# Convolution and two gated layers in fp32: other slots for the next tile's transposes and taps, and the next load ahead of the store

**Profile.** How to read it: one execution, slowest core, us unless ns; L and a number is a source line. 1 busy time by engine, 2 the same in 40 slices (tenths; PEclk the granted TensorE clock), 3 DMA queues, 4 the chain that set the end, 5 groups by cost and what they waited for, 6 DMA issues and landing times.

```text
span 2373.8 us, 57021 instructions
## 1 busy us (share of the span) xinstructions
PE 2286.3 (96%) x19470; PEld 1997.7 (84%) x19470; DVE 1851.5 (78%) x2509; ACT 1705.8 (72%) x2836; POOL 1468.8 (62%) x1059
## 2 busy tenths in 40 slices
PE   5899999999999999999999999999999999999998
PEld 4789798888889888888898888998788988888886
DVE  8688877888877888777888778887778887788853
ACT  5876777766777667777667777677776677776674
POOL 6766666566566666566666665665666666656664
PEclk9999999999999999999999999999999999999999
DMA  4100000000000000000000000000000000000001
GB/s 109 37 8 15 0 13 13 13 13 7 7 13 13 13 13 0 13 13 13 13 9 4 13 13 13 13 0 13 13 13 13 12 1 13 13 13 13 2 7 21
DMA packets 208238, 32.94 MB, mean 14 GB/s; under 512 B 203088, under 2 KB 207184, under 8 KB 208208
## 3 DMA queue, kind: packets, MB, share of 16 engines
q1 hardware_dynamic: 208208, 32.53, 7.8%
HBM read 19.92 MB, written 12.58 MB: 14 GB/s over the span
## 4 chain that ended last, share of the span: by engine, by line
PE 44%; issue 22%; DVE 19%; POOL 9%; ACT 4%; DVEq 1%; POOLq 0%; SPq 0%; DMA 0%; ACTq 0%
PE h_ps L374 18%; PE acc L381 16%; PE acc_tail L388 11%; POOL g_lo L794 9%; DVE in_ftail L687 6%; DVE gate L642 5%; DVE in_f L687 4%; DVE in_f L683 1%; DVE in_tail L700 1%; ACT in_tail L558 1%; DVE in_ftail L651 1%; ACT in_hi L552 1%; ACT in_twin L555 1%; ACT pre L525 1%; ACT g_hi L540 0%
## 5 line engine op out<-in xcount | busy, mean ns | idle before, releaser
L794 POOL TENSOR_TENSOR g_lo<-gate,g_hi 128x512 fp32r<-128x512 f32 x1024 | 1428.9, 1417 | 857.1 <-ACT g_hi L540 855.7
L381 PE MATMUL acc<-g_hi,wout 64*128 64x512 f32 x4096 | 1429.9, 389 | 1.7 <-POOL g_lo L794 1.7
L374 PE MATMUL h_ps<-in_hi,win_hi 64*128 64x512 f32 x2048 | 808.3, 395 | 60.8 <-DVE in_tail L700 46.5
L540 ACT ACTIVATE g_hi<-gate 128x512 fp32r<-128x512 f32 x1024 | 613.7, 631 | 326.4 <-DVE gate L642 275.6
L381 PEld LDWEIGHTS acc<-g_hi,wout 64*128 64x128 f32 x4096 | 756.2, 185 | 66.4 <-issue 3.1
L388 PE MATMUL acc_tail<-g_lo,wout 64*128 64x512 f32 x2048 | 807.4, 394 | 0.0
L388 PE MATMUL acc_tail<-g_hi,wout 64*128 64x512 f32 x2048 | 805.6, 393 | 0.0
L374 PE MATMUL h_ps<-in_lo,win_hi 64*128 64x512 f32 x2048 | 803.2, 392 | 0.0
L374 PE MATMUL h_ps<-in_hi,win_lo 64*128 64x512 f32 x2048 | 800.3, 391 | 0.0
L381 PE MATMUL acc<-g_lo,wout 64*128 64x512 f32 x2048 | 800.2, 391 | 0.0
L374 PE MATMUL h_ps<-in_tail,wtail_hi 64*128 64x512 f32 x2048 | 798.1, 390 | 0.0
(11 more groups left out here) (72 smaller groups left out, 2359.3 us busy)
## 6 DMA issues: line engine op xcount, KB each, us to landing
x_in<-in_x SPq DMA_DIRECT2D x128, 64.0 KB, 2.2
out_dram<-o_blk SPq DMA_DIRECT2D x128, 64.0 KB, 1.8
blk_tail<-in_x SPq DMA_DIRECT2D x64, 64.0 KB, 2.2
out_dram<-blk_tail SPq DMA_DIRECT2D x64, 64.0 KB, 1.8
stage<-in_moe_w_out SPq DMA_DIRECT2D x6, 384.0 KB, 3.3
stage<-in_moe_w_in SPq DMA_DIRECT2D x3, 512.0 KB, 3.5
stage<-in_moe_w_in SPq DMA_DIRECT2D x6, 256.0 KB, 4.3
gate<-in_moe_w_out SPq DMA_DIRECT2D x2, 384.0 KB, 11.0
```

The source lines that it names most:

```text
L374: return pe.matmul(chunk_of(h_ps, q, half), w, x, start=start, stop=stop)
L381: return pe.matmul(acc[pair][:, :], wout[layer][rows, 2 * q + half, cols], g[rows, :], start=start, stop=stop)
L540: act.activation(chunk_of(g_hi, q, half), chunk_of(gate, q, half), ACT.Copy).then_inc(ghi_ready, 1)
L794: pool.tensor_tensor(chunk_of(g_lo, q, half), chunk_of(gate, q, half), chunk_of(g_hi, q, half).bitcast(F32), ALU.subtract).then_inc(glo_re ...
```

**Timings so far.**

| | before |
|---|---|
| median of 3 runs | 2375.68 us (2374.58 to 2376.42) |
| the profiled execution's own time | 2375.52 us |
| its span | 2373.8 us |
| TensorE products | 2286.3 us (96%), 19470 instructions |
| TensorE weight loads | 1997.7 us (84%) |
| VectorE | 1851.5 us (78%), 2509 |
| ScalarE | 1705.8 us (72%), 2836 |
| GpSimd | 1468.8 us (62%), 1059 |
| granted clock, mean | 0.997 |
| DMA | 32.94 MB, mean 14 GB/s |

**Task.**

```python
w = softmax(weight)                              # 8 heads x 7 taps
x = sum_k w[head, k] * x_pad[:, s + k, head]     # x: 4 x 4096 x 192, 6 zeros in front
h = x @ moe_w_in                                 # 192 -> 2048
x = (h * cos(h)) @ moe_w_out                     # 2048 -> 192
h = x @ moe2_w_in
out = (h * clip(h + 3, 0, 6) / 6) @ moe2_w_out
```

**Modification.** The convolution of a tile is spread over both phases ahead of its use. The transposes of x for tile k+2 stand at the end of the layer-2 phase, behind the result's; the halo goes to slot 0 of the following layer-1 phase, four taps to its slots 1, 4, 6 and 7, and the other ten to slots 0 to 4 of the layer-2 phase; the split is in slot 5 instead of 6. In the first phase the taps stay two a slot, and its split stays in slot 6. The load of x for tile k+2 is queued ahead of the store of tile k-2; the last two turns of the loop are unrolled. The products that TensorE does before the first phase are now 84 of 64 rows instead of 10 of 128 rows, and start two taps earlier.

```diff
-WARM_STEP = 9
+WARM_STEP = 7
+WARM_SERIES = 8
...
-        SPLIT_SLOT = SLOTS - 2
+        SPLIT_SLOT = SLOTS - 3
         TURN_SLOT = SLOTS - 1
+        CONV_FIRST = [4, 4, 6, 8, 10, 12, 14, 14, 14]
+        CONV = {0: [0, 0, 1, 1, 1, 2, 2, 3, 4], 1: [4, 6, 8, 10, 11, 14, 14, 14, 14]}
         TURNS = 19
-        STEPS_AHEAD = 4
...
+        def conv_range(ph, q):
+
+            done = CONV_FIRST if ph.setup == 0 else CONV[ph.layer]
+            return range(done[q], done[q + 1])
+
+        def splits_convolved(ph, q):
+
+            return ph.convolved is not None and (ph.layer == L2 or ph.setup == 0) and q == split_slot(ph)
+
+        def split_slot(ph):
+
+            return SPLIT_SLOT + 1 if ph.setup == 0 else SPLIT_SLOT
...
         def first_phase():
-            return Phase(L1, 0, 0, None, 0, None, 1, 1, 2, 0, L2)
+            return Phase(L1, 0, 0, None, 0, None, 2, 1, 0, L2)
...
-            return [Phase(L1, k, base, L1 if first else L2, 2 * k - 1, None, None, None, None,
-                          1 if first else None, L1),
-                    Phase(L2, k - 1, base + SLOTS, L1, 2 * k, None if first else k - 2,
-                          None if last else k + 1, 1, 3, 2 if first else None, L2)]
+            more = None if last else k + 1
+            late = isinstance(k, int) and k + 2 >= TILES
+            return [Phase(L1, k, base, L1 if first else L2, 2 * k - 1, None, None, more, 1 if first else None, L1),
+                    Phase(L2, k - 1, base + SLOTS, L1, 2 * k, None if first else k - 2, None if late else k + 2,
+                          more, 2 if first else None, L2)]
...
-            with sp.Fori(2, TILES - 1) as k:
-                load_x(k + 1)
+            load_x(3)
+            with sp.Fori(2, TILES - 2) as k:
+                load_x(k + 2)
                 store(k - 2)
-            for i in range(TILES - 3, TILES):
+            for i in range(TILES - 4, TILES):
                 store(i)
...
+            def warm_unit(rows, moving):
+                dst = h_ps[:, 1, TOK:W] if rows is UP else acc[1][:, :]
+                return pe.matmul(dst, win_hi[L1][rows, HALF_FF - P:HALF_FF], moving[L1][rows, 0:TOK],
+                                 start=True, stop=True)
+
             def warm_up():
 
-                pe.wait_ge(whi_done, 1)
+                pe.wait_ge(whi_done, 2)
                 pe.wait_ge(conv_step, WARM_STEP)
-                for _ in range(WARM_PRODUCTS):
-                    pe.matmul(h_ps[:, 1, TOK:W], win_hi[L1][:, 0:P], win_hi[L1][:, 0:TOK], start=True, stop=True)
+                for _ in range(WARM_PRODUCTS + WARM_SERIES):
+                    for rows in (LOW, UP):
+                        warm_unit(rows, win_hi)
+                for _ in range(WARM_SERIES):
+                    warm_unit(LOW, win_hi)
+                    warm_unit(UP, wtail_hi)
+                for _ in range(WARM_SERIES):
+                    for rows in (LOW, UP):
+                        warm_unit(rows, win_hi).then_inc(warmed, 1)
+                for _ in range(WARM_SERIES):
+                    for rows in (LOW, UP):
+                        pe.wait_ge(whi_done, 2)
+                        warm_unit(rows, win_hi)
...
@@ scalar, phase @@
-                    if ph.convolved is not None and q == SPLIT_SLOT:
+                    if splits_convolved(ph, q):
                         act.wait_ge(conv_step, len(STEPS) * (ph.convolved + 1))
                         split_high(L1, L1)
...
@@ vector, phase @@
                     if ph.convolved is not None:
-                        if ph.setup != 0 and q == 0:
-                            turn_x(ph.convolved)
+                        if ph.layer == L1 and ph.setup != 0 and q == 0:
                             put_halo(ph.convolved)
-                        n = (q - ph.conv_from) * ph.rate + (STEPS_AHEAD if ph.setup == 0 else 0)
-                        if q >= ph.conv_from:
-                            for m in range(n, min(n + ph.rate, len(STEPS))):
-                                conv_taps(ph.convolved, m)
-                        if q == SPLIT_SLOT:
+                        for m in conv_range(ph, q):
+                            conv_taps(ph.convolved, m)
+                        if splits_convolved(ph, q):
                             split_low_main(L1, L1, ph.convolved - 1)
                             split_low_tail(L1, L1, ph.convolved - 1)
...
                     if ph.result is not None and q == TURN_SLOT:
                         turn_result(ph.result, result_turn(ph))
+                    if ph.turned is not None and q == TURN_SLOT:
+                        turn_x(ph.turned)
```

More of the change, by code:

```diff
@@ L22 @@
 HALF_PI = float(np.float32(np.pi / 2))
-Phase = namedtuple("Phase", "layer tile base before number result convolved conv_from rate setup source")
+Phase = namedtuple("Phase", "layer tile base before number result turned convolved setup source")
 def conv_moe_kernel(nc, x, weight, w_in1, w_out1, w_in2, w_out2, out):
@@ L190, in conv_moe_kernel @@
         taps_spread = sem("taps_spread")
+        warmed = sem("warmed")
         taps_ready = sem("taps_ready")
@@ L296, in turn_phases @@
             last = isinstance(k, int) and k == TILES - 1
-            return [Phase(L1, k, base, L1 if first else L2, 2 * k - 1, None, None, None, None,
-                          1 if first else None, L1),
-                    Phase(L2, k - 1, base + SLOTS, L1, 2 * k, None if first else k - 2,
-                          None if last else k + 1, 1, 3, 2 if first else None, L2)]
+            more = None if last else k + 1
[3 more added lines that the diff above has]
+                          more, 2 if first else None, L2)]
         def last_phase():
-            return Phase(L2, TILES - 1, END - SLOTS, L2, 2 * TILES - 1, TILES - 2, None, None, None, None, L1)
+            return Phase(L2, TILES - 1, END - SLOTS, L2, 2 * TILES - 1, TILES - 2, None, None, None, L1)
         def splits_last(ph, q):
@@ L506, in _ @@
                 phase(ph)
-            with pe.Fori(2, TILES - 1) as k:
+            with pe.Fori(2, TILES - 2) as k:
                 for ph in turn_phases(k):
                     phase(ph)
-            for ph in turn_phases(TILES - 1):
-                phase(ph)
+            for k in (TILES - 2, TILES - 1):
+                for ph in turn_phases(k):
+                    phase(ph)
             phase(last_phase())
@@ L612, in _ @@
                 phase(ph)
-            with act.Fori(2, TILES - 1) as k:
+            with act.Fori(2, TILES - 2) as k:
                 for ph in turn_phases(k):
                     phase(ph)
-            for ph in turn_phases(TILES - 1):
-                phase(ph)
+            for k in (TILES - 2, TILES - 1):
+                for ph in turn_phases(k):
+                    phase(ph)
             phase(last_phase())
@@ L771, in _ @@
             put_halo(1)
-            for n in range(STEPS_AHEAD):
+            for n in range(CONV_FIRST[0]):
                 conv_taps(1, n)
@@ L776, in _ @@
                 phase(ph)
-            with dve.Fori(2, TILES - 1) as k:
+            with dve.Fori(2, TILES - 2) as k:
                 for ph in turn_phases(k):
                     phase(ph)
-            for ph in turn_phases(TILES - 1):
-                phase(ph)
+            for k in (TILES - 2, TILES - 1):
+                for ph in turn_phases(k):
+                    phase(ph)
             phase(last_phase())
```

**Outcome.** New time over old: 0.975, so faster.

The changed kernel takes 2316.51 us (2315.51 to 2316.89), against 2375.85 us for the kernel before in the same series: ratio 0.975, interval 0.9733 to 0.9767. That is 59.3 us less, where 47 were predicted; 2316.5 lies just under the forecast range of 2317 to 2350. Two executions in later series, 8700 us of the kernel before and 8250 us of the kernel with the store first, were in a slow state of the chip and are left out of all comparisons.

The account below looks back on a forecast made before the run. TensorE was taken to bound the steady part, losing 1.57 us a tile to two waits. From 2375.7, minus 47 for 30 tiles, plus 4 for new waits, minus 4 at the start: about 2329 us, range 2317 to 2350.

Parts of the forecast that it names:

- both waits: Once a tile each, TensorE waits for next input's low part (29.0 us) and layer-2 gate (11.8 us); both expected gone.
- TensorE as the bound of the steady part: Between 1075 and 1150 us TensorE is busy 73.42 us of 75; a tile needs 70.4 us and takes about 72.
- The size of the waits: Steady part: the two TensorE waits together cost 1.57 us a tile, 47 us over all tiles.
- The number of tiles: Steady part: the saving of 1.57 us a tile was counted for 30 tiles.
- 4 us given back for new waits in layer 1: Work moved into layer-1 slots may make a slot late by some tenths; 4 us subtracted from the gain.
- The strongest case for a slower time: Layer-1 taps and halo, 1.77 us each, delay fraction in five slots by 0.6 us: 3 us a tile, about 2420.
- 4 us from more products before the first phase: Start: more products should raise TensorE's rate earlier; of about 5 us possible, 4 counted.
- The slot of the split: Split a slot earlier: ready more than a slot ahead of its reader, against 1.1 us too late before.

**Why the prediction was wrong, and where it was right.**

**The main cause of the measured 59.3 us.** VectorE fell behind in the layer-2 phase because GpSimd's running made its taps (the multiplications of the convolution) long, 1.77 us against 0.73, and TensorE waited for it twice a tile. The change spreads that work, so that in the steady part VectorE is never behind at a point where TensorE needs it: a tile went from 72.37 to 70.29 us. The proof of the first half is a run of the kernel before with GpSimd's low part cut to an eighth of its columns (most of the low product left out): the tap's median fell from 1.25 to 0.77 us, both waits disappeared and a tile went from 72.37 to 70.29 us, exactly the tile of the changed kernel, with no instruction of VectorE moved. With that cut the two kernels took 2308.2 and 2308.4 us. The proof of the second half is the changed kernel with the four taps back in layer 2: VectorE was busy as long as before (1853.2 us against 1851.5), and 51 of the 59 us stayed. That the four taps themselves got shorter in the idle stretches of GpSimd comes on top.

**TensorE as the bound of the steady part, and both waits gone: right.** From 300 to 2200 us the changed kernel's TensorE waits for nothing; before, it was 40.8 us.

**The size of the waits: this is the step that failed.** The prediction priced a tile's gain at the 1.57 us of listed waits. It set the work of a tile at 70.4 us, which is nearly what it measured (70.29), and the whole at about 72, but didn't measure the whole: from drain to drain it was 72.37, 2 us above the work. The measured gain is 2.08 us a tile. A wait costs more than is listed: steps between starts of products of one stream are 0.23 us, but a product is drawn 0.39 us long, so 0.16 us of each gap are counted as busy, and the step behind it is 0.10 us too long. 0.26 us for each of two waits is 0.52 a tile, over about 28 tiles 14.6 us. The same 0.26 fits a second kernel: with the split alone moved in the kernel before, two waits listed at 2.04 us made a tile 2.57 us longer than in the changed kernel. And in a third, with all taps back in layer 2, a tile took 0.34 us longer, 8.5 us in all, with almost nothing in the list.

**The number of tiles: 30 was too many.** About 28 tiles show the gain (2.08 x 28 = 58 us of 59); that is 3 us less than the prediction's count.

**4 us given back for new waits in layer 1: none came in the steady part, about 3 us at the start.** The prediction feared taps of 1.77 us there. In the layer-1 slots of one tile of the changed kernel the four moved taps took 0.48, 0.47, 0.75 and 0.74 us, and ScalarE's next step came after them anyway. The halo's four copies took 2.9 us in slot 0 and TensorE waited for nothing behind them. The strongest case for a slower time, 3 us a tile from late fractions, falls with it. In the second phase of all, though, a tap of 1.80 us stands ahead of the split that TensorE waits for: the wait grew from 2.96 to 4.62 us, and the granted clock was at half for 3.4 us behind it. With this tap one slot later the kernel took 2312.8 us, about 3 us less.

**4 us from more products before the first phase: did not come.** With the old products put back the changed kernel took 2316.7 us against 2316.5. They end at 25 us, TensorE then idles 4.9 us, and the granted clock falls to half (1.2 of 2.4 GHz) from 27.0 to 37.2 us. Even with 44 more products, which keep the clock at full, the time is 2315.6 us: TensorE then has gaps instead, which end with gates of VectorE. Of the 59 us, about 1 comes from the start as a whole, with the loss by that tap in it.

In sum: 47 predicted, plus 14.6 for the hidden part of the waits, minus 3 for the count of tiles, plus 4 for new waits that the steady part didn't have and minus 3 for the start, which gave 1 where 4 were counted, is 59.6, against 59.3.

**The slot of the split.** The prediction named it among the causes. It is none: with the split put back into slot 6 the changed kernel took 2316.5 us. Moved alone in the kernel before, it costs 15 to 17 us (2391.4 us), since ScalarE then stands 4.81 us in slot 5 until the last tap, and the gates of the next slots are late.

**The order of load and store.** The prediction gave it no price. With the store first the kernel took 2546.4 us: VectorE waited about 9 us a tile for x, and TensorE 6.1 us. It is what lets the transposes stand at the end of the phase.

**What stays open.** The transposes and the halo weren't moved by themselves: the taps of layer 1 need x transposed before. So the 59 us are parted only into 8.5 for the four taps, with all else in its new place, and the rest. Of the 8 us that both kernels gain at the start when GpSimd's work is cut, the cause wasn't looked for; the zeroing of the low part and the shorter instructions both act there. The 0.26 us a wait is read from two gaps and agrees with the tiles of two kernels; why the first product behind a gap is 0.10 us late isn't shown.

**What to carry to other kernels.**

Price a wait of TensorE by the steps between the starts of its products, not by the idle time listed: here each cost 0.26 us more, and a step of 0.52 us in place of 0.23 wasn't listed at all, so a busy share of 98 to 100% is no proof that it never waits. Best of all, measure a whole round from one instruction to the same one of the next round. When an engine lags, compare the long and the short executions of one instruction with what its neighbours do at that moment: moving 4 of 14 taps out of the crowded phase, to where GpSimd idled, was worth 8.5 us. Move a reader only where its data has already landed; a queue's order can cost more (230 us here) than the whole change gains.

**What the runs showed of the hardware that was not expected.**

- An instruction of VectorE with two inputs in SBUF (a tap behind the first) takes 0.73 us when it starts while GpSimd is idle and 1.77 us when GpSimd is in its 128x512 subtraction; a gate, with one input in PSUM, stays at 0.69 us. With GpSimd's instructions shortened from 1.42 to 0.45 us (mean), the longest tap of the first 128 columns is 0.83 us. The Trainium skill, "SBUF — State Buffer", section "SBUF: two separate sides", says that a VectorE instruction with two SBUF inputs and a GpSimd instruction that reads SBUF shut each other out for a whole instruction. These runs agree: the tap is longer by 1.04 us, less than one subtraction of GpSimd, and GpSimd's pair of subtractions at 1069.59 us is drawn out to 3.32 us against 2.74 for the pair before it.
- It isn't only the taps with two inputs. The two first taps of a tile, with one input of 512 columns and the factor, took 1.54 and 1.51 us in the kernel before and take 0.48 and 0.47 in the changed one, where they start while GpSimd is idle. A copy of 6 columns takes 0.15 us, and 1.28 when it starts just after a subtraction has begun, while transposes stay at 0.66 to 0.71 us. From VectorE's timeline of the changed kernel, two copies that start within subtractions, and the two first taps:

```profile
1072.82 1.28 DVE L709 COPY halo<-xT 128x6 f32 x1
...
1074.08 1.27 DVE L709 COPY halo_tail<-xT_tail 64x6 f32 x1
...
1077.95 0.48 DVE L719 TENSOR_SCALAR in_f<-xT,taps 128x512 f32<-128x512 f32 x1
...
1092.01 0.47 DVE L719 TENSOR_SCALAR in_ftail<-xT_tail,taps 64x512 f32<-64x512 f32 x1
```

- Behind a wait of 4.62 us the granted clock was at half for 3.4 us, behind one of 2.96 us at the same place it did not fall. With the store first and TensorE waiting 6.1 us in each tile, the mean granted clock from 300 to 2200 us was 0.96.
- In the kernel before, the windows from 30 to 40 us give a granted clock of 1.00 while products there start 0.43 us apart, as they do at half clock, and 0.23 after. The figure for that stretch can't be right; the starts of the products tell the rate.
